# Order of copies and of hi/lo splits on VectorE and ScalarE in a fused fp32 attention and two-MLP kernel

**Trace summary.** One profiled execution on the slowest core, in us unless ns is written; L12 is line 12 of the kernel. 1 busy time (PEld: TensorE's weight loads), 2 busy tenths in 40 slices (PEclk: granted clock), 3 DMA queues, 4 the chain that ended last, 5 costly groups with the idle time before them and its releaser, 6 DMA issues.

```text
span 845.5 us, 14773 instructions
## 1 busy us (share of the span) xinstructions
PE 816.4 (97%) x5584; PEld 729.5 (86%) x5584; DVE 611.5 (72%) x976; ACT 336.6 (40%) x605; POOL 284.7 (34%) x348
## 2 busy tenths in 40 slices
PE   5799999989999999999999999999999999999998
PEld 4688887779999899998999998988898988898887
DVE  3677779987668766667668866768866768866654
ACT  3656655633324432433226433244333244333321
POOL 5876668743322332133321411311311311311100
PEclk9999999999999999999999999999999999999999
DMA  7766676111111011101112312211511211511202
GB/s 184 208 159 151 163 197 175 38 50 51 50 51 50 26 50 51 50 27 49 50 51 75 100 50 61 90 50 51 173 51 58 92 50 50 175 51 55 71 1 74
DMA packets 128731, 68.98 MB, mean 82 GB/s; under 512 B 63392, under 2 KB 117152, under 8 KB 128672
## 3 DMA queue, kind: packets, MB, share of 16 engines
q1 hardware_dynamic: 128672, 68.18, 28.5%
HBM read 63.44 MB, written 4.72 MB: 81 GB/s over the span
## 4 chain that ended last, share of the span: by engine, by line
PE 75%; DVE 11%; SPq 8%; issue 3%; POOL 1%; ACT 0%; DMA 0%; DVEq 0%; POOLq 0%; ACTq 0%
PE ps L1040 36%; PE ps L1098 22%; PE ps L1069 11%; PE ps L1199 2%; SPq L294 2%; DVE mu L880 1%; DVE wa L748 1%; SPq L303 1%; SPq L306 1%; SPq L275 1%; DVE a L886 1%; SPq L283 1%; DVE g L892 1%; PE ps L1178 1%; DVE xb L760 1%
## 5 line engine op out<-in xcount | busy, mean ns | idle before, releaser
L1040 PE MATMUL ps<-xb,wa 128*128 128x384 f32 x2016 | 406.4, 338 | 4.3 <-DVE mu L880 2.0
L1040 PEld LDWEIGHTS ps<-xb,wa 128*128 128x128 f32 x2016 | 354.6, 188 | 28.3 <-DVE mu L880 4.6
L433 POOL TENSOR_TENSOR rw<-rw 128x256 f32<-128x256 f32 x48 | 42.4, 884 | 449.9 <-DMA rw<-in_moe_w_in 212.1
L880 DVE TENSOR_TENSOR mu<-ps,mu 128x384 f32<-128x384 f32 x132 | 73.3, 555 | 126.7 <-PE ps L1040 126.1
L1069 PE MATMUL ps<-g,r 128*128 128x512 f32 (+1 forms) x576 | 125.5, 339 | 1.7 <-DVE g L892 1.1
L1098 PE MATMUL ps<-w2h_even,g 128*128 128x512 f32 x432 | 113.8, 394 | 2.0 <-DVE osb L925 2.0
L644 ACT ACTIVATE a<-a 128x384 f32<-128x384 f32 x72 | 37.9, 526 | 192.3 <-DVE a L880 192.3
L1098 PE MATMUL ps<-w2h_odd,g 128*128 128x512 f32 x432 | 112.5, 393 | 0.0
L748 DVE TENSOR_TENSOR wa<-rw,wa 128x1024 fp32r<-128x1024 f32 x96 | 108.4, 1130 | 1.3 <-ACT wa L507 1.0
L1069 PEld LDWEIGHTS ps<-g,r 128*128 128x128 f32 x576 | 97.1, 188 | 12.3 <-issue 2.3
L1098 PEld LDWEIGHTS ps<-w2h_even,g 128*128 128x128 f32 x432 | 79.6, 188 | 14.5 <-DVE osb L925 2.8
(11 more groups left out here) (86 smaller groups left out, 865.3 us busy)
## 6 DMA issues: line engine op xcount, KB each, us to landing
rw<-in_moe_w SPq DMA_DIRECT2D x48, 256.0 KB, 3.2
rw<-in_moe_w_in SPq DMA_DIRECT2D x48, 256.0 KB, 3.1
w2r<-in_moe_w_out SPq DMA_DIRECT2D x48, 256.0 KB, 2.8
qn<-in_q SPq DMA_DIRECT2D x32, 144.0 KB, 3.1
kn<-in_k SPq DMA_DIRECT2D x32, 144.0 KB, 3.4
vw<-in_v SPq DMA_DIRECT2D x32, 144.0 KB, 3.0
out<-osb SPq DMA_DIRECT2D x18, 256.0 KB, 2.2
wn<-in_moe_w SPq DMA_DIRECT2D x16, 256.0 KB, 3.1
```

Source lines behind the costliest of these rows:

```text
L880: nc.vector.tensor_tensor(o, half_bank(k, i), term, ALU.add).then_inc(sum_ready, 1)
L1040: e = nc.tensor.matmul(ps[:, (k + i) % 2, 0:TH], wa[:, k % 2, l, A_SLOT[i], a * P:(a + 1) * P], xb[:, i, r, a, :], start=(i in (0, 1, 4) a ...
```

**Starting point.**

| what | value |
|---|---|
| median of 3 runs | 850.5 us (849.07 to 853.4) |
| profiled execution, its own time | 847.36 us |
| its span | 845.5 us |
| TensorE matmul busy | 816.4 us (97%) |
| VectorE busy | 611.5 us (72%) |
| ScalarE busy | 336.6 us (40%) |
| GpSimd busy | 284.7 us (34%) |

**Reference program.**

```python
def _moe_ref(x, w1, w2, w3, w_out):        # 512 -> 1024 -> 512
    a = x @ w1
    b = x @ w2
    h = a * b @ w3
    return (h @ w_out).astype(np.float32)

def _moe2_ref(x, w_in, w_out):             # 512 -> 2048 -> 512
    h = x @ w_in
    g = h * (1.0 / (1.0 + np.exp(-h)))
    return (g @ w_out).astype(np.float32)
```

**Patch.** Second MLP: `store_out` gets a list of blocks. ScalarE copies blocks 0 and 2 ahead of its last SiLU and block 4 at the end as before; VectorE copies block 1 ahead of `split_g` 2, block 3 between the two splits and block 5 behind them. First MLP: on VectorE, `hidden_low(n, 2)` goes ahead of `multiply(n, 3)`; where a tile's sums are copied out (`x2_now`), the first x2 copy and `hidden_low(n, 3)` go behind add 6; `hidden_low(n, 1)` moves into the next set, behind its first add. On ScalarE `hidden_high(n, 3)` goes behind the next set's `take_m1`.

```diff
ScalarE
@@ for k in range(SETS)
                 take_m1(k)
+                if c % 2 == 0 and 0 < k <= SETS1:
+                    hidden_high(n - 1, 3)
...
+                if k > SETS1 and c == 0:
+                    store_out((k - SETS1) // PER - 1, (0, 2))
...
                 if k >= SETS1:
                     silu(k, 3)
-                elif to_b:
-                    hidden_high(n, 3)
...
                 if k > SETS1 and c == 0:
-                    store_out((k - SETS1) // PER - 1)
+                    store_out((k - SETS1) // PER - 1, (4,))
...
-            store_out(TILES - 1)
+            store_out(TILES - 1, (0, 2, 4))
VectorE
@@ for k in range(SETS)
                 dve.wait_ge(m1_ready, k + 1)
+                if c % 2 == 0 and 0 < k <= SETS1:
+                    dve.wait_ge(h_mul, 4 * n)
                 add(k, 1, mid, m1)
@@ odd sets of the first MLP
                     add(k, 5, m1, m1)
-                    if c == 1 and k > PER:
-                        store_x2(k // PER - 1, 0)
-                    hidden_low(n, 3)
+                    x2_now = c == 1 and k > PER
+                    if not x2_now:
+                        hidden_low(n, 3)
                     multiply(n, 2)
                     if new:
                         tokens_low(v, 2)
                     dve.wait_ge(sum_ready, 5 * k + 1)
                     add(k, 6, mid, mid)
+                    if x2_now:
+                        store_x2(k // PER - 1, 0)
+                        hidden_low(n, 3)
+                    hidden_low(n, 2)
                     multiply(n, 3)
-                    hidden_low(n, 2)
                     if new:
                         tokens_low(v, 3)
-                    if c == 1 and k > PER:
+                    if x2_now:
                         store_x2(k // PER - 1, 1)
                     hidden_low(n, 0)
-                    hidden_low(n, 1)
                 else:
+                    if 0 < k <= SETS1:
+                        hidden_low(n - 1, 1)
@@ other sets
                     add(k, 6, a4[:, 1, :], mid)
+                    out = (k - SETS1) // PER - 1 if k > SETS1 and c == 0 else None
+                    if out is not None:
+                        store_out(out, (1,))
                     if k >= SETS1:
                         split_g(k, 2)
+                    if out is not None:
+                        store_out(out, (3,))
+                    if k >= SETS1:
                         split_g(k, 3)
+                    if out is not None:
+                        store_out(out, (5,))
...
-                    if k > SETS1 and c == 0:
-                        store_out((k - SETS1) // PER - 1)
-            store_out(TILES - 1)
+            store_out(TILES - 1, (1, 3, 5))
```

More of the change, by code:

```diff
@@ L654, in store_x2, with store_out @@
                 copy_act(x[:, b, t * T:t * T + WIDE], ps[:, 2 + b, :]).then_inc(x2_wide, 1)
-            def store_out(t):
-                for tb in range(0, TB, 2):
+            def store_out(t, blocks):
+                for tb in blocks:
                     act.wait_ge(out_sum, (TB - 1) * t + tb + 1)
@@ L916, in store_x2, with store_out @@
                                       ps[:, 6 + half, :].rearrange("p (b t) -> p b t", b=2)).then_inc(x2_rest, 1)
-            def store_out(t):
-                for tb in range(1, TB, 2):
+            def store_out(t, blocks):
+                for tb in blocks:
                     if tb < TB - 1:
```

**Estimate beforehand.** TensorE was taken to bound both MLPs, with only its waits to win: 2.5 us in the second MLP, 1.4 us at the first's tile ends and 1.4 us in ordinary groups, 5.3 us in all, giving 845.2 us, between 842.5 and 848.5.

**After the run.** Change in run time: -0.96%.

| what | before | after |
|---|---|---|
| median | 849.79 us (4 runs, 847.98 to 853.4) | 841.42 us (4 runs, 840.1 to 841.89) |
| ratio | | 0.9904, 95% interval 0.9876 to 0.9931 |
| profiled execution's span | 845.5 us | 839.9 us |
| TensorE matmul busy | 816.4 us | 816.2 us |
| start of the first set of the first MLP | 172.3 us | 174.0 us |

A forecast was written before the change was run, and what follows sets the result against it.

The forecast's parts named there:

- The bound: Both MLPs: TensorE is busy nearly throughout; only its waits for VectorE at group and tile ends can be won.
- Second MLP, 2.5 us forecast: Second MLP's tile ends: both waits for output copies go, 2.0 us, and with the weight loads' restart 2.5 us.
- three us before it is wanted: Second MLP's tile end: block 1's copy, directly behind the add, ends near 596.7, three us before TensorE needs it.
- Ordinary groups of the first MLP: First MLP: second low half one multiply earlier removes waits up to 0.2 us, 1.1 us listed, taken as 1.4 us.
- First MLP's tile ends: First MLP: add 6 ahead of the x2 copy and low halves earlier win 0.7 us at each of two tile ends.
- The strongest way to slower: Next set's start: weight copy and split delayed about 0.55 us, reaching TensorE in twelve groups, 6.6 us, 857 us; held unlikely.

**Why the prediction was right in its direction and too small in its size.**

**The main cause of the measured 1.0%.** TensorE's work is unchanged (816.4 us busy before, 816.2 us after). Most of its waits for VectorE and ScalarE in the two MLPs went, 7.0 us by the starts of the sets: 3.0 us behind the two tile ends of the second MLP, 2.4 us in six ordinary sets of the first, 1.0 us in the two sets that open its later tiles, and 0.5 us in the two sets behind its tile ends. With the second MLP's part of the change alone the kernel took 0.9969 of the time before, with the first MLP's part alone 0.9951; together that is 0.9920, or 6.8 us.

**The bound.** That TensorE bounds both MLPs and only its waits can be won held.

**Second MLP, 2.5 us forecast for the output blocks copied one by one.** The mechanism was right, the size a little low. The sets behind the two tile ends fell from 17.17 and 17.19 to 15.66 us each, 3.04 us, and the second MLP's part alone did exactly this. The first VectorE copy now ended at 594.03; TensorE came to the output banks at 595.19, 1.2 us later, and to the bank of that copy three matmuls after that. The "three us before it is wanted" of the prediction was misread: it runs to 599.84, when the late matmuls began, but TensorE had been free for them 1.23 us before that, so 1.9 us were to spare. The listed waits were 1.23 and 0.74 us and the gains 1.51 and 1.53 us. At the second tile end TensorE had stopped once more, for add 6, and of that stop only 0.48 us of idle weight load was listed.

**Ordinary groups of the first MLP (the even sets 4, 6, 12, 14, 20 and 22), 1.4 us forecast for one low half ahead of a multiply.** This is the step that failed, and in two ways. The size was read off the listed idle times, 0.16 to 0.24 us a group; the sets fell by 0.40 us each, 2.4 us for the six. In set 4 the product matmuls of 384 columns are each shown 0.34 us long (the profile models their ends, not their starts), while twelve in a row start every 0.18 us. From the first of them to the l2 part it was 2.44 us with the wait and 2.12 us without: 0.32 us lost where 0.16 us is listed. A wait therefore first uses up the overlap, some 0.16 us, before any idle time is shown, and the first six matmuls behind it run slower (1.29 against 1.21 us), which makes up the 0.40 us. The Trainium skill, "TensorE: Matmul & The Clock Gate", section "Step-by-step: what each phase is for", says that in a stream the drain of one matmul overlaps the fill of the next, which a single matmul cannot hide; this trace agrees, by the 0.32 us lost where 0.16 us is listed. The cause was also told too simply. With only the third low half put ahead of the last multiply, and ScalarE's order kept, these six sets became just 1.15 us shorter and the first MLP 0.4 us longer, because the late multiply held up ScalarE's fourth high half, and behind that the copy of the next set's first product, for which TensorE waited up to 0.6 us. With only the fourth quarter's high and low half moved into the next set, behind that copy, the first MLP became 1.0 us shorter and the six sets stayed. With both moves it became 4.2 us shorter, and the six sets the full 2.4 us.

**First MLP's tile ends, 1.4 us forecast for moving the x2 copy behind add 6.** TensorE's wait of 0.56 us for add 6 went. The assumption that the low halves for the next l2 part also come earlier held for 0.3 us only: they now queue behind the copy, and TensorE, which is there 0.8 us earlier, waited 0.81 and 0.97 us for them instead of 0.31 and 0.34 us. The sets behind the two tile ends gained 0.50 us. With the two other moves and with the x2 copy left where it was they were 0.28 us shorter still, so this move gave nothing; put into VectorE's idle time ahead of add 4 it made them 1.54 us shorter than the change did. That the term's sum nearly fits (1.5 us) is chance: 1.0 us comes from the sets that open a tile, 12.93 and 12.90 us before and 12.42 us each after, where TensorE had waited for ScalarE's copy of the first product. Before:
```profile
265.60 1.33 PE L1040 MATMUL ps<-xb,wa 128*128 128x384 f32 x6 [0.17 <-ACT mu L507]
```
The prediction had no such term; the moved fourth quarter alone brings 0.9 us of it.

**The strongest way to slower, ScalarE's weight copy delayed by 0.55 us in every group.** It did not come. The delay is there, and VectorE bears it. Its waits for the weight copy, from 180 us on, before:
```profile
DVE wa L748 <- ACT wa L507: 1.0, 4, 0.3
```
and after:
```profile
DVE wa L750 <- ACT wa L507: 2.3, 11, 0.2
```
Eleven waits of 0.2 us at most, in place of four, and none of them reaches TensorE, which has no wait for weights in its list. As the prediction had it, VectorE's idle time took the delay up; in set 4 it stands between the two halves of the weight split. Before:
```profile
221.35 0.56 DVE L880 TENSOR_TENSOR mu<-ps,mu 128x384 f32<-128x384 f32 x1 [1.20 <-PE ps L1040]
```
and after:
```profile
222.35 0.56 DVE L882 TENSOR_TENSOR mu<-ps,mu 128x384 f32<-128x384 f32 x1 [0.49 <-PE ps L1054]
```

**The time, 845.2 us forecast with 842.5 as the lower end, 841.4 measured.** Of the 3.8 us, 1.7 us are the mis-sized terms (7.0 against 5.3 us). The time before that the sum started from was 0.7 us higher than in the comparison. The last 1.4 us, from 7.0 to the 8.4 us between the medians, lie within the interval of the ratio (5.9 to 10.5 us). The four runs before were rather long ones: in two later comparisons the kernel before took 847.98 us (15 runs) and 848.19 us (8 runs), 1.6 to 1.8 us less. No run gives the 1.4 us to the change: in eight profiles set 0 started anywhere from 172.3 to 179.5 us, with attention's code the same in all, and in the changed kernel's profile it started later than before (174.0 against 172.3 us).

**What to carry to other kernels.**

Where a pipelined engine is the limit, don't add up the idle times that the profile lists: compare the start-to-start time of a stretch with the same stretch where nothing waits; here the price of one stop of TensorE was its listed idle time and 0.2 to 0.3 us, and a stop that showed no idle time of TensorE's matmuls at all still cost 0.2 us (set 4 took 11.53 us in place of 11.31 with only the third low half put ahead of the multiply). On an in-order engine, moving an operation ahead moves another one behind, and that one's consumer on a third engine can be the next to hold things up, so write down for each moved operation who waits for it; two moves that are worth little or less than nothing alone can be worth several microseconds together. A copy with no hurry belongs where its engine stands idle, not behind the urgent operation in a queue that is just as urgent further down.

**What the runs showed of the hardware.**

A low half on VectorE (`TENSOR_TENSOR`, 128x384, both inputs in SBUF) takes 0.55 us when GpSimd is quiet and mostly 0.89 to 1.11 us while GpSimd prepares the next weights; a GpSimd operation takes 0.73 to 0.75 us alone and up to 1.11 us beside them. An add with one input in PSUM stays at 0.54 to 0.56 us. The Trainium skill, "SBUF — State Buffer", section "Who interferes with whom", says that a VectorE instruction with two SBUF inputs contends with a GpSimd instruction that reads SBUF; these durations agree, since the low half slows only beside GpSimd and the add from PSUM does not. It matters for the order: a multiply ahead of the needed low half, and the low half itself, cost 0.8 and 1.1 us just there and not 0.55.

TensorE's clock was at 2.4 GHz throughout the MLPs before and after (granted share 1.00 from 170 us on), but not in every run. With the first MLP's part alone it fell to 1.2 GHz just as set 0 of the first MLP handed over to set 1 (stretches; columns: us of the stretch, busy us of PE, PEld, DVE, ACT and POOL, granted clock as a share of 2.4 GHz averaged over the stretch, share of DMA, GB/s):
```profile
176.00:182.00 6.00, 4.37 (x22) 3.41 (x22) 6.00 (x9) 1.02 (x2) 2.91 (x3) 1.00 0.00 1
182.00:186.00 4.00, 4.00 (x15) 4.00 (x15) 0.78 (x2) 0.33 (x1) 2.04 (x4) 0.57 0.44 131
```
Within it, from 182.4 to 185.6 us, the granted share is 0.50, and from 186 us on it is 1.00 again. TensorE had been busy 4.37 of the 6.00 us before, with waits for VectorE among them. The same happened with the third low half put ahead of the last multiply and the fourth quarter moved into the next set, and in no other profile; in these two, sets 0 and 1 took 19.47 and 19.46 us, in the others 18.27 to 18.55. So this costs about a microsecond where it strikes. The changed kernel has the same first MLP as the first of the two and did not show it, so it does not come with the new order every time. Inside attention the clock fell too, in the changed kernel from 28 to 35 and from 45 to 49 us:
```profile
28.00:35.00 7.00, 6.39 (x56) 5.08 (x47) 2.30 (x3) 1.83 (x4) 6.93 (x6) 0.51 0.85 245
```
The profile of the kernel before had no such stretch, with attention's code the same; the seven others had one or two. Set 0 started earliest, at 172.3 us, in the one without, and latest, at 179.5 us, in the one with the longest falls (the second MLP's part alone, 34.7 to 41.5 and 48.4 to 55.2 us), so these falls go with the spread between executions. They don't explain all of it: two profiles with 6.8 us of fall in attention had set 0 start at 173.1 and 175.7 us, and what else moves it was not tried.
